# Top-32 attention, a gated layer and eight experts: the first dense layers from slot 22, x rounded in two steps

**Profiler page.** The page is one execution under the profiler, slowest core; times in us unless marked ns, Lnnn a source line. Parts: engine busy times, 40 slices in busy tenths (PEclk is TensorE's granted clock), DMA queues, the critical chain, the costliest instruction groups (busy, mean ns, idle before and its releaser), DMA issues.

```text
span 1264.7 us, 23792 instructions
## 1 busy us (share of the span) xinstructions
PE 1179.8 (93%) x8132; PEld 1049.2 (83%) x8132; DVE 909.6 (72%) x1997; ACT 746.7 (59%) x1579; POOL 678.8 (54%) x714
## 2 busy tenths in 40 slices
PE   4666899999999999999999999999979999998998
PEld 3555789999799899889999979999767888887886
DVE  7999999999899998998999989500661553334500
ACT  5877777776788777778776667622014343433342
POOL 3766766544556545455554444422115776676833
PEclk9877899999999999999999999999969999998999
DMA  5221212311331320231131131051335135554100
GB/s 135 79 79 50 74 24 58 104 33 25 79 91 29 99 62 26 55 92 43 48 100 32 25 90 53 5 192 59 118 111 184 66 129 180 177 178 162 39 10 12
DMA packets 151284, 101.44 MB, mean 80 GB/s; under 512 B 81597, under 2 KB 130749, under 8 KB 151168
## 3 DMA queue, kind: packets, MB, share of 16 engines
q1 hardware_dynamic: 143664, 83.71, 22.8%
q0 software_dynamic: 4000, 11.28, 2.5%
q10 hardware_dynamic: 3504, 4.93, 1.1%
HBM read 90.46 MB, written 11.27 MB: 80 GB/s over the span
## 4 chain that ended last, share of the span: by engine, by line
PE 84%; DVE 12%; issue 1%; ACT 1%; POOL 0%; DMA 0%; POOLq 0%; SPq 0%; DVEq 0%; ACTq 0%
PE mB L1295 23%; PE mB L1308 15%; PE sB L1519 7%; PE mB L1519 7%; PE oB L1372 6%; PE sB L1347 6%; PE tB L1407 5%; DVE top L850 5%; DVE work L862 4%; PE mB L1524 3%; PE sB L1524 3%; PE tB L1559 2%; PE oB L1392 1%; PE mB L1318 1%; PE tB L1249 1%
## 5 line engine op out<-in xcount | busy, mean ns | idle before, releaser
L850 DVE MAX8 top<-work 128x8 f32<-128x576 f32 x432 | 304.2, 746 | 0.0
L662 POOL TENSOR_TENSOR score<-score,under 128x576 f32<-128x576 f32 x144 | 185.3, 1287 | 155.1 <-ACT under L1124 152.7
L1295 PE MATMUL mB<-x_hi,w_hi 128*128 128x256 f32 (+1 forms) x768 | 235.9, 307 | 4.7 <-POOL x_lo L703 2.4
L1295 PE MATMUL mB<-x_lo,w_hi 128*128 128x256 f32 (+1 forms) x768 | 228.4, 297 | 0.0
L1295 PE MATMUL mB<-x_hi,w_lo 128*128 128x256 f32 (+1 forms) x768 | 228.3, 297 | 0.0
L862 DVE MATCH_REPLACE8 work<-top,work 128x576 f32<-128x576 f32 x288 | 211.8, 743 | 0.0
L1308 PE MATMUL mB<-hT,wo 128*128 128x256 f32 (+1 forms) x768 | 195.2, 406 | 0.0
L1308 PEld LDWEIGHTS mB<-hT,wo 128*128 128x128 f32 x768 | 142.0, 190 | 35.1
L895 DVE CAST e_hi<-e_raw 128x4096 fp32r<-128x4096 f32 x16 | 48.1, 3004 | 161.3 <-SPq L635 115.8
L1295 PEld LDWEIGHTS mB<-x_hi,w_hi 128*128 128x128 f32 x768 | 146.9, 191 | 5.2 <-issue 2.6
L1295 PEld LDWEIGHTS mB<-x_lo,w_hi 128*128 128x128 f32 x768 | 147.1, 192 | 0.0
(11 more groups left out here) (179 smaller groups left out, 2415.7 us busy)
## 6 DMA issues: line engine op xcount, KB each, us to landing
e_raw<-in_moe_w_dram SPq DMA_DIRECT2D x16, 2048.0 KB, 12.2
wo<-in_moe_w_out_dram SPq DMA_DIRECT2D x32, 768.0 KB, 4.8
vsb<-in_v_dram SPq DMA_DIRECT2D x64, 128.0 KB, 2.5
qraw<-in_q_dram SPq DMA_DIRECT2D x63, 64.0 KB, 2.1
kraw<-in_k_dram SPq DMA_DIRECT2D x31, 128.0 KB, 2.5
rows_dram<-yrow ACTq DMA_DIRECT2D x15, 256.0 KB, 2.0
hT<-in_moe_w_a_dram SPq DMA_DIRECT2D x12, 256.0 KB, 3.1
hT<-in_moe_w_b_dram SPq DMA_DIRECT2D x12, 256.0 KB, 2.9
```

Of the source, the lines that this page charges most:

```text
L662: pool.tensor_tensor(score[:, m % RING, 0:S], score[:, m % RING, 0:S], under[:, :], ALU.subtract).then_inc(masked, 1)
L850: ins = dve.max(best8, src)
L1295: ins = pe.matmul(bank[:, 0:size], ww[:, w, kk, at], x[:, kk, 0:size], start=n == 0, stop=n == 3 * KD - 1)
```

**Starting point.**

| | us |
|---|---|
| median of 3 runs | 1262.09 (1261.81 to 1264.53) |
| the profiled execution, its time | 1266.61 |
| the profiled execution, its span | 1264.7 |
| TensorE busy | 1179.8 (93%) |
| VectorE busy | 909.6 (72%) |
| ScalarE busy | 746.7 (59%) |
| GpSimd busy | 678.8 (54%) |

**Task.**

```python
def _attn_ref(q, k, v):                      # q, k, v: 4 x 8 x 576 x 64, float32
    scores = (1.0 / np.sqrt(D)) * np.matmul(q, k.transpose(0, 1, 3, 2))
    kth = np.partition(scores, -32, axis=-1)[..., -32:-31]
    scores = np.where(scores >= kth, scores, -1000000000.0)
    attn = np.exp(scores - np.max(scores, axis=-1, keepdims=True))
    attn = attn / (np.sum(attn, axis=-1, keepdims=True) + 1e-09)
    return np.matmul(attn, v)
...
# x = heads side by side: 2304 tokens x 512
x = (x @ w_a) * (x @ w_b) @ w_out            # 512 -> 1536 -> 512
...
def _moe2_ref(x, w_gate, w1, w2):            # 8 experts, 512 -> 1024 -> 512
    logits = x @ w_gate
    expert_idx = np.argmax(logits, axis=1)
    probs = softmax(logits)
    gate_w = probs[np.arange(N), expert_idx]
    for e in range(E):
        mask = expert_idx == e
        out[mask] = gate_w[mask, None] * (np.maximum(x[mask] @ w1[e], 0.0) @ w2[e])
```

**Modification.** It does the following:

- `A_FIRST` is 22 in place of 25: the 24 a and b units and the 48 steps of y of the first 256 tokens are laid over slots 22 to 44 in place of 25 to 44.
- Their x is rounded and lowered in two steps, the first three pairs of heads in slot 19 and the fourth in slot 22, ahead of the mask and the pieces of weights of the slot. The counts of `x_high` and `x_low` grow by one (`x_count`).
- The pieces of w_a and w_b come in another order (a third of the columns of both matrices at a time), TensorE waits for eight pieces at each third in place of all 24, and they are staged in `wo` in place of `hT`. The first loads of `wo` wait for all pieces.
- `spread_at` always comes one slot behind P times V (before: two slots behind it in most cases), P times V waits for the copy of the turn before, and the sums and reciprocals of the odd tiles come after round i = 2 of the search in place of i = 1.

```diff
--- before.py
+++ after.py
@@ -38,7 +38,7 @@
 
 HEADS_FIRST, HEADS_REST = 4, 5
 A_FROM, B_FROM = 28, 9
-A_FIRST = 25
+A_FIRST = 22
 
 
 def dense_plan(slots, n_ff, n_d, sizes, posts, a_from):
@@ -163,7 +163,7 @@
         B_RING = 3
         b_sb = sb1("b_sb", [P, B_RING, WIDEST])
         hT = sb1("hT", [P, KF, WIDEST])
-        stage_w = hT[:, :, :].rearrange("p k c -> p (k c)")
+        stage_w = wo[:, :, :, :].rearrange("p j k n -> p (j k n)")
         STAGES = 6
         yT = sb1("yT", [P, KD, WIDEST])
         yrow = sb1("yrow", [TP, DM])
@@ -309,6 +309,10 @@
         out_done = [sem(f"out_done{j}") for j in range(Y2)]
 
 
+        def piece_of(w):
+
+            return w // KD % 2, w % KD, w // (2 * KD)
+
         FIRST_PLACE = [mB[:, i, :] for i in range(3)] + [tB[:, 512:1024]]
 
         UNIT, TILE, BEGIN = [], [], []
@@ -416,13 +420,7 @@
         def spread_at(g, s):
 
 
-            for lag in (LAG_V + 1, LAG_V + 2):
-                got = last_of(stage(g, s, lag))
-                if got:
-                    soon = (got[1] + 2) % SLOTS not in LAST or got[1] == SLOTS - 1
-                    if soon == (lag == LAG_V + 1):
-                        return got
-            return None
+            return last_of(stage(g, s, LAG_V + 1))
 
         def q_cols(m):
 
@@ -485,7 +483,14 @@
         BASE_AT = Y_END[KD - 2]
         AT_TAIL = slice(REST, P)
 
+        TURN_END = [BEGIN[u + 1] - 1 for u in range(PAIRS)]
         X_SLOT = (BEGIN[PAIRS] + LAG_X, LAG_X - 1)
+        ROUND_FIRST = (TURN_END[2] + LAG_V + 2, TURN_END[3] + LAG_V + 1)
+
+        def x_count(batch, c):
+
+            return 2 * batch + c + 2
+
         INITS = 6
 
 
@@ -544,14 +549,16 @@
 
                 if w >= STAGES:
                     sp.wait_ge(w_low, w - STAGES + 1)
-                src, kk, c = (w_a, w_b)[w // (3 * KD)], w // 3 % KD, w % 3
+                which, kk, c = piece_of(w)
                 sp.dma_start(stage_w[:, w % STAGES * PIECE:(w % STAGES + 1) * PIECE],
-                             src[kk * P:(kk + 1) * P, c * PIECE:(c + 1) * PIECE]).then_inc(piece_in[w % STAGES], 16)
+                             (w_a, w_b)[which][kk * P:(kk + 1) * P, c * PIECE:(c + 1) * PIECE]).then_inc(piece_in[w % STAGES], 16)
 
             def load_wo(batch, c, d):
                 i = (2 * batch + c) * KD + d - 2
                 if i >= 0:
                     made(sp, ("y", i // KD % 2, i % KD), i // KD // 2 + 1)
+                else:
+                    sp.wait_ge(w_low, PIECES)
                 sp.dma_start(wo[:, d % 2, :, :], w_out[:, d * P:(d + 1) * P].rearrange("(k p) n -> p k n", p=P)
                              ).then_inc(wo_in[d % 2], 16)
 
@@ -567,8 +574,9 @@
             def batch(g):
                 for s in range(SLOTS):
                     if g > 0:
-                        if s in (4 if g == 1 else 5, 6):
-                            load_wo(g - 1, 0, 3 if s == 6 else 2)
+                        more_wo = (3, 5) if g == 1 else (5, 6)
+                        if s in more_wo:
+                            load_wo(g - 1, 0, 2 + more_wo.index(s))
                         if s in (8, 9):
                             load_wo(g - 1, 1, s - 8)
                         if s in (23, 25):
@@ -610,8 +618,8 @@
                         load_piece(s + 4)
                     if g == B and s == 10:
 
-                        sp.wait_ge(x_high, 2 * B)
-                        sp.wait_ge(x_low, 2 * B)
+                        sp.wait_ge(x_high, x_count(B - 1, 1))
+                        sp.wait_ge(x_low, x_count(B - 1, 1))
                         load_expert(0)
 
             def load_expert(e):
@@ -697,15 +705,22 @@
                         pool.tensor_tensor(hT[:, f, 0:SIZES[c]], hT[:, f, 0:SIZES[c]], b_sb[:, f % B_RING, 0:SIZES[c]],
                                            ALU.mult).then_inc(mlp_hidden, 1)
 
-            def lower_x(chunk, c):
-
-                pool.wait_ge(x_high, chunk + 1)
+            def lower_x(batch, c):
+
+                pool.wait_ge(x_high, x_count(batch, c))
                 pool.tensor_tensor(x_lo[:, :, 0:SIZES[c]], xT[:, :, FROM[c]:FROM[c] + SIZES[c]],
                                    x_hi[:, :, 0:SIZES[c]].bitcast(F32), ALU.subtract).then_inc(x_low, 1)
 
+            def lower_first_x(step):
+
+                of = (slice(0, PAIRS - 1), slice(PAIRS - 1, PAIRS))[step]
+                pool.wait_ge(x_high, step + 1)
+                pool.tensor_tensor(x_lo[:, of, 0:SIZES[0]], xT[:, of, 0:SIZES[0]],
+                                   x_hi[:, of, 0:SIZES[0]].bitcast(F32), ALU.subtract).then_inc(x_low, 1)
+
             def routing_tables():
-                pool.wait_ge(x_high, 2 * B)
-                pool.wait_ge(x_low, 2 * B)
+                pool.wait_ge(x_high, x_count(B - 1, 1))
+                pool.wait_ge(x_low, x_count(B - 1, 1))
                 pool.iota(rank8[:, :], pattern=[[-1, E]], base=E, channel_multiplier=0,
                           allow_small_or_imprecise_dtypes=True).then_inc(pool_set, 1)
                 pool.memset(ones[:, :], 1.0).then_inc(pool_set, 1)
@@ -727,26 +742,33 @@
 
             def batch(g):
                 for s in range(SLOTS):
+                    early = g == 0 and s <= ROUND_FIRST[1]
+                    if early:
+                        scale_x(spread_at(g, s))
+                    if g == 0 and s in ROUND_FIRST:
+                        lower_first_x(ROUND_FIRST.index(s))
                     mask(stage(g, s, LAG_EXP))
                     w = s - FIRST_SPLIT if g == 0 else -1
                     if 0 <= w < PIECES:
 
                         pool.wait_ge(w_high, w + 1)
-                        at = w % 3 * PIECE
-                        pool.tensor_tensor(w_lo[:, w // (3 * KD), w // 3 % KD, at:at + PIECE],
+                        which, kk, c = piece_of(w)
+                        at = slice(c * PIECE, (c + 1) * PIECE)
+                        pool.tensor_tensor(w_lo[:, which, kk, at],
                                            stage_w[:, w % STAGES * PIECE:(w % STAGES + 1) * PIECE],
-                                           w_hi[:, w // (3 * KD), w // 3 % KD, at:at + PIECE].bitcast(F32),
+                                           w_hi[:, which, kk, at].bitcast(F32),
                                            ALU.subtract).then_inc(w_low, 1)
                     what = turning(g, s)
                     if what:
                         lower_qk(what)
                     widen(stage(g, s, LAG_V))
-                    scale_x(spread_at(g, s))
+                    if not early:
+                        scale_x(spread_at(g, s))
                     hidden(dense_units(g, s))
-                    if s == X_SLOT[0] and g < B:
-                        lower_x(2 * g, 0)
+                    if s == X_SLOT[0] and 0 < g < B:
+                        lower_x(g, 0)
                     if s == X_SLOT[1] and g > 0:
-                        lower_x(2 * g - 1, 1)
+                        lower_x(g - 1, 1)
                     if s == X_SLOT[1] and g == B:
                         routing_tables()
 
@@ -873,7 +895,7 @@
                                 find()
                             for _, take in rounds:
                                 take()
-                        if i == 1:
+                        if i == 2:
                             sums(stage(g, s + 1, LAG_REC))
 
             for g in range(B + 1):
@@ -1095,9 +1117,33 @@
                     made(act, ("b", 1 - c, KF - 1), batch + 1 if c else batch)
                 act.copy(x_hi[:, :, 0:SIZES[c]], xT[:, :, FROM[c]:FROM[c] + SIZES[c]]).then_inc(x_high, 1)
 
+            def round_first_x(step):
+
+                of = (slice(0, PAIRS - 1), slice(PAIRS - 1, PAIRS))[step]
+                act.wait_ge(x_copied, (NX_FIRST * (PAIRS - 1) // PAIRS, NX_FIRST)[step])
+                act.copy(x_hi[:, of, 0:SIZES[0]], xT[:, of, 0:SIZES[0]]).then_inc(x_high, 1)
+
+            def copy_out(got):
+
+                if not got:
+                    return
+                hf, m, n = got
+                turn, slot = turn_no(hf, m), (turn_no(hf, m) - 1) % 2
+                at = slot * 2 * P
+                act.wait_ge(rec_spread, turn)
+                if turn > 2:
+                    act.wait_ge(x_copied, turn - 2)
+                if TILE[m] == MIXED:
+                    act.copy(ox[:, slot, :].rearrange("p (h c) -> p h c", h=2)[:, :, 0:REST],
+                             oB[:, at:at + 2 * P].rearrange("p (h c) -> p h c", h=2)[:, :, 0:REST]
+                             ).then_inc(o_copied, 1)
+                else:
+                    act.copy(ox[:, slot, :], oB[:, at:at + 2 * P]).then_inc(o_copied, 1)
+
             def batch(g):
                 for s in range(SLOTS):
 
+                    early = g == 0 and s <= ROUND_FIRST[1]
                     got = stage(g, s, 0)
                     if got:
                         _, m, n = got
@@ -1107,11 +1153,16 @@
```

(36 more changed lines are left out.)

**Forecast.** VectorE's searches pace the first batch up to about 138 us, then TensorE sets the time to the end. Of 7.2 us moved, 3.5 to 4 are kept: 1262.1 - 3.8 = 1258.3 us, range 1255.0 to 1262.0.

**Outcome.** Run time went up by 2.3%.

The changed kernel takes 1293.61 us (median of 4 runs, 1292.12 to 1294.45), the kernel before 1263.31 us beside it: ratio 1.0228, 95% interval 1.0214 to 1.0241. It is 30 us slower.

The account below looks back on a forecast made before the run.

Parts of the forecast that it names:

- The first term: First batch, slots 22 to 24: 7.2 us of dense work moved into TensorE's waits for searches, 3.5 to 4 us kept.
- VectorE's pace: First batch up to 250 us: VectorE, busy 49.83 of 50 us, can't be hurried, so 3.5 to 4 of 7.2 us kept.
- let the gain last to the end: Later batches: more dense work per slot, TensorE paces them, so the gain lasts: 1262.1 - 3.8 = 1258.3.
- opposite case: Closer spread and copy-out: TensorE waits for ScalarE or GpSimd 0.1 us in some 48 turns, 5 us in all; time 1263.5.
- the reciprocal's own lateness: Slot 46: its reciprocal comes three rounds into the next search pair, 8.9 us by estimate, at 241.5 us.
- the copies of the product: Copy-out, within some 48 turns: with the closer spread it makes TensorE wait about 0.1 us each, 5 us in all.

**Why the prediction was wrong.**

The prediction was 1258.3 us in a range of 1255 to 1262; the kernel took 1293.61.

**The main cause.** The change moves the spread of the reciprocals one slot closer to P times V, and GpSimd's program was left as it was: in each slot it subtracts the turned queries and keys first and widens the reciprocal after (it copies it to 128 columns, as `wide_rec`, which the spread reads). In a slot in which queries are turned, the subtraction waits for ScalarE's seven copies, 2.4 us, and takes 2.2 us itself; the reciprocal, long ready, stands behind it, and TensorE, which wants it a slot earlier than before, stops for up to 2.5 us. With these two steps of GpSimd exchanged and nothing else, the time fell from 1293.6 to 1259.0 us. The closer spread put alone into the kernel before took 1294.7 us.

**Why the old kernel did not show it.** Its GpSimd was in the same order and no quicker. The timelines of TensorE and of GpSimd in it, at the same place of the program:

```profile
268.33 0.29 PE L1347 MATMUL sB<-keys,q_low 128*128 128x288 f32 x1
...
270.23 0.32 POOL L652 TENSOR_TENSOR q_low<-qk_full,q_both 64x64 fp32r<-64x64 f32 x1 [0.16 <-issue]
270.76 0.29 POOL L675 COPY wide_rec<-rec 128x128 f32<-128x128 f32 x1 [0.21 <-issue]
```

TensorE had ended the scores of slot 50 at 268.6 us and went on to its transposes at 269.42; the spread with this wide_rec was a slot off, behind the scores of 275.28. A spread in slot 50 would have had to wait until 271.05 us, 2.4 us behind the scores; the stall measured in the changed kernel is 2.48 us. The rows that predict the stall were in the trace before: when GpSimd ends, against when TensorE would now ask.

**How 2.5 us become 30.** From 250 to 800 us TensorE idles 15.0 us more (18.4 against 3.4). Six of its 14 waits for wide_rec are of 2.0 to 2.5 us, the others of 0.8 us or less. Behind each of the six the clock is granted at half for some 3 us: 24 dense matmuls that take 3.52 us took 5.06 behind the stall at 299 us. Behind the others it stays full. Read in windows of 1 us, the granted clock falls short of full by 10.3 us in sum over the stretch, and by nothing in the kernel before. Together that is 25.3 of the 28.2 us by which the start of ScalarE's copy of the scores (one in each slot) has fallen back from slot 48 to slot 138 against the kernel before; 2.9 us stay open.

Two other kernels bear this out. With the reciprocals back behind the earlier round, and with the closer spread alone in the kernel before, the waits from 250 to 800 us are the same (18.3 and 18.4 us). But one and two of the six long stalls were not followed by a lower clock, and the clock's shortfall is 8.5 and 6.8 us. From slot 48 to the last they fell back by 26.9 and 25.3 us, where the changed kernel fell back by 28.5.

The Trainium skill, TensorE: Matmul & The Clock Gate, section What's actually happening, has the clock go between 1.2 and 2.4 GHz by how busy the array has been. The rows of the changed kernel agree: 0.50 granted behind the stall of 2.48 us, 1.00 before it and from 278 us on. Why the same stall left the clock at 1.00 in two other kernels is not shown.

**The first term, dense work moved into TensorE's idle time, came out in size.** The prediction took 7.2 us moved, capped by VectorE's pace at 3.5 to 4 us kept: a reciprocal wanted in slot 46 would come only at 241.5 us. With the widening moved ahead, the copies of the scores run 6.8 us ahead of the old kernel at slot 38, 4.2 us at slot 46, and 4.1 us at the last slot, with VectorE busy 49.83 of 50 us from 200 to 250. The reciprocal for slot 46 came at 241.3 us and TensorE did not wait for it; the lead was cut in slot 42, where TensorE waited 2.45 us for an earlier reciprocal, followed by some 3 us of half clock. So the limit was of the kind foreseen, at another place, and that the size fits so well is in part luck. The measured gain is 0.36% (0.25 to 0.47%), some 4.6 us. The changed kernel itself, with the widening behind the subtractions, shows none of it: it is 0.18 us ahead at slot 46.

**The step that failed** was the wait of the closer spread. The prediction's sum had no term for it and let the gain last to the end. Its opposite case took 0.1 us in each of 48 turns, 5 us in all (1258.3 and 5 make 1263.3, not the 1263.5 that it gave). It weighed the reciprocal's own lateness and the copies of the product, and put no price on where the widening stands in GpSimd's program. Some 14 of the 41 wide spreads from 250 to 800 us waited, up to 2.5 us each and 18.4 us in sum, and the half clock behind the long ones took 10.3 us more.

**The later reciprocals did not make the loss.** With them back behind the earlier round, and all else as changed, the time was 1291.6 us, 2.0 us from the changed kernel. From 250 to 800 us the widening waited only once for the reciprocal itself (1.1 us). With the widening moved ahead they do cost some lead: it fell from 6.6 to 3.8 us over the wait in slot 42. The widening ahead together with the early reciprocals was not run.

**The new waits on the copies of the product** cost little: in the changed kernel TensorE waited for them 2.5 us in all, and in none of the slots behind 250 us. With the closer spread alone in the kernel before they were 8.6 us, all before 250 us.

**What to carry to other kernels.**

When a consumer is moved one stage closer to its producer, read in the old trace when the producer ends and what stands before it in its engine's program, not only when its input is ready; an operand that is ready can stand behind an unrelated wait. Move the producer ahead of that wait in the same change. On a TensorE that is nearly full, price a recurring stall at its idle time plus the half-clock stretch that can follow it, here some 1.7 us more (10.3 us over six) for one of 2 to 2.5 us, and nothing for one of 0.8 us or less.

**What the runs showed of the hardware.**

A single stall of 2.48 us, with no other stall within 10 us, was followed by a granted clock of 0.50 in place of 1.00 for some 3 us. This did not happen each time: of 18 stalls of 2.0 to 2.5 us behind 250 us, six in each of the three kernels with the closer spread and the widening behind the subtractions, 15 were followed by the half clock and 3 were not. No stall of 0.8 us or less in that stretch was followed by it. That the half clock cost two thirds as much as the added idle time (10.3 against 15.0 us) was not expected.
